# Attention scores alternating between the two PSUM banks of a head, with the maxima ahead of the other VectorE work of a step

**Profiler page.** One profiled execution on the slowest core, in us unless ns is written; L12 is line 12 of the kernel. 1 busy time (PEld: TensorE's weight loads), 2 busy tenths in 40 slices (PEclk: granted clock), 3 DMA queues, 4 the chain that ended last, 5 costly groups with the idle time before them and its releaser, 6 DMA issues.

```text
span 697.4 us, 12709 instructions
## 1 busy us (share of the span) xinstructions
PE 661.7 (95%) x4576; PEld 597.5 (86%) x4577; DVE 462.4 (66%) x1091; ACT 304.4 (44%) x704; POOL 289.6 (42%) x273
## 2 busy tenths in 40 slices
PE   5889899869999999999999999999999999999996
PEld 5776777659999999999899889988998998899885
DVE  3688887646888888858665476556655665666463
ACT  2777777506767776735132233223312331333120
POOL 4777777443222122205422552354245324532515
PEclk9999999989999999999999999999999999999999
DMA  6624425337677777720001110110011001100003
GB/s 205 231 88 169 161 73 175 111 114 257 215 235 246 240 247 236 242 91 30 31 18 45 61 51 12 60 61 32 30 61 61 31 31 60 61 31 1 1 0 137
DMA packets 30090, 73.98 MB, mean 106 GB/s; under 512 B 5584, under 2 KB 5584, under 8 KB 30032
## 3 DMA queue, kind: packets, MB, share of 16 engines
q1 hardware_dynamic: 28128, 66.84, 29.3%
q0 software_dynamic: 1584, 5.15, 2.1%
q10 hardware_dynamic: 320, 1.22, 0.6%
HBM read 65.64 MB, written 7.55 MB: 105 GB/s over the span
## 4 chain that ended last, share of the span: by engine, by line
PE 88%; issue 3%; DVE 3%; POOL 2%; DMA 1%; ACT 1%; SPq 0%; DVEq 0%; POOLq 0%; ACTq 0%
PE wide L1566 26%; PE bank L1536 16%; PE bank L1415 7%; PE wide L1536 6%; PE wide L1429 6%; PE bank L1352 4%; PE wide L1304 4%; PE bank L1336 3%; PE bank L1417 3%; PE wide L1431 3%; PE bank L1490 2%; PE bank L1319 2%; PE wide L1490 1%; PE bank L1279 1%; PE wide L1309 1%
## 5 line engine op out<-in xcount | busy, mean ns | idle before, releaser
L1257 DVE SCALAR_TENSOR_TENSOR acc<-wide,p,acc 128x512 f32<-128x512 f32 x135 | 101.4, 751 | 72.6 <-PE wide L1566 72.6
L567 POOL TENSOR_TENSOR bias<-cum_bc,cum_col 64x64 f32<-64x64 f32 (+4 forms) x80 | 57.7, 730 | 32.3 <-ACT probs L708 27.3
L636 POOL TENSOR_TENSOR wr1l<-stages,wr1h 128x1024 fp32r<-128x1024 f32 x8 | 19.2, 2401 | 103.3 <-ACT wr1h L785 103.3
L636 POOL TENSOR_TENSOR wr0l<-stages,wr0h 128x1024 fp32r<-128x1024 f32 x7 | 16.8, 2400 | 101.2 <-ACT wr0h L785 101.2
L948 DVE CUSTOM_DVE_ANT_0 bias<-wide,bias 64x64 f32<-64x64 f32 (+4 forms) x80 | 38.6, 484 | 29.7 <-PE wide L1309 22.1
L1566 PE MATMUL wide<-wr0h,hT0l 128*128 128x512 f32 x144 | 56.1, 389 | 0.0
L1566 PE MATMUL wide<-wr1h,hT1h 128*128 128x512 f32 x144 | 56.1, 389 | 0.0
L1566 PE MATMUL wide<-wr1h,hT1l 128*128 128x512 f32 x144 | 56.1, 389 | 0.0
L1566 PE MATMUL wide<-wr0h,hT0h 128*128 128x512 f32 x144 | 56.1, 389 | 0.0
L1566 PE MATMUL wide<-wr0l,hT0h 128*128 128x512 f32 x144 | 56.0, 389 | 0.0
L1566 PE MATMUL wide<-wr1l,hT1h 128*128 128x512 f32 x144 | 56.0, 389 | 0.0
(11 more groups left out here) (304 smaller groups left out, 2146.8 us busy)
## 6 DMA issues: line engine op xcount, KB each, us to landing
stages<-in_moe_w SPq DMA_DIRECT2D x96, 512.0 KB, 4.3
cum_bc<-cum_dram SPq DMA_DIRECT2D x6, 576.0 KB, 7.9
x_rows<-x_slots SPq DMA_DIRECT2D x7, 384.0 KB, 4.6
v_nat<-in_v SPq DMA_DIRECT2D x8, 320.0 KB, 3.1
q_raw<-in_q SPq DMA_DIRECT2D x8, 288.0 KB, 3.0
k_raw<-in_k SPq DMA_DIRECT2D x8, 288.0 KB, 3.7
cum_bc<-cum_dram ACTq DMA_DIRECT2D x2, 576.0 KB, 5.1
x_dram<-x_nat SPq DMA_DIRECT2D x1, 1024.0 KB, 5.8
```

Source lines behind the costliest of these rows:

```text
L567: g.tensor_tensor(bias[u % BIASES][0:R, 0:K], cum_bc[0:R, bass.ds((4 * odd + 2 * pl + hh) * S, K)], cum_col[0:R, i, bass.ds(it * 4 + (2 * ...
L636: g.tensor_tensor(wr[r % 2][1][:, W2AT:ROUND_W], stage[slot], wr[r % 2][0][:, W2AT:ROUND_W].bitcast(F32), ALU.subtract).then_inc(m["w2_lo" ...
L1257: ins = ve.scalar_tensor_tensor(out=acc[:, t, :], in0=y, scalar=p_, in1=acc[:, t, :], op0=ALU.mult, op1=ALU.add)
```

**Timings so far.**

| | before |
|---|---|
| median of three runs | 698.1 us |
| profiled execution, its own time | 699.29 us |
| its span | 697.4 us |
| PE busy | 661.7 us (95%) |
| DVE busy | 462.4 us (66%) |
| ACT busy | 304.4 us (44%) |
| POOL busy | 289.6 us (42%) |
| in 60 to 100 us: PE, DVE, ACT, POOL busy | 35.90, 31.50, 31.16, 28.98 us of 40 |
| the same stretch: granted clock, DMA share | 1.00, 0.34 |

**Task.**

```python
# attention: batch 2, 8 heads, 576 positions, head size 64
scores = (q @ k.T) / 8
cum = cumsum(maximum(s, 0))
scores = where(causal, -1e9, scores + minimum(-(cum[:, None] - cum[None, :]), 0))
attn = exp(scores - max(scores)); attn = attn / (sum(attn) + 1e-9)
x = (attn @ v) as 1152 rows x 512
# MoE 1: 8 experts, the one of the largest gate logit, 512 -> 1024 -> 512
x = gate * (maximum(x @ w1[e], 0) @ w2[e])
# MoE 2: all 4 experts, 512 -> 1024 -> 512, weighted by given probabilities
out = sum over e of p[e] * (maximum(x @ w1[e], 0) @ w2[e])
```

**Patch.** The scores of unit 2 go to the second bank of each head. Unit 4 does its second half of the keys (288 to 576, with the mask) first, in that second bank, and then the first half in the first bank; each half has a wait of its own. Units 2 and 3 and the first-done half of unit 4 wait for maxima two units back instead of one. On VectorE both maxima of a step come first, then the copy of the probabilities, the addition to the sums, the normalisation and the reciprocal. The splits of the next pair's q and k into high and low parts come one step earlier on ScalarE and VectorE.

```diff
-        def score_parts(K):
-            return ((0, 0, SPLIT), (512, SPLIT, S)) if K > 512 else ((0, 0, K),)
+        def score_parts(i):
+            if i == 4:
+                return (512, SPLIT, S), (0, 0, SPLIT)
+            return ((512 if i == 2 else 0, 0, KEYS[i]),)
...
# ScalarE, end of a step
+                if following is not None and n % NT == 0:
+                    q_high(*following)
                 if following is not None and n % NT == 1:
-                    q_high(*following)
-                if following is not None and n % NT == 2:
                     k_high(following[1])
...
# VectorE, a step
                 if n < PAIR_UNITS:
                     maximum(it, n, 0)
+                    maximum(it, n, 1)
+                if turn_u is not None:
+                    copy_probs(it, turn_u)
                 if sum_u is not None:
                     ve.tensor_scalar(sums_eps[sum_u % 2][0:R, :], ...
-                if n < PAIR_UNITS:
-                    maximum(it, n, 1)
-                if turn_u is not None:
-                    copy_probs(it, turn_u)
+                if out_u is not None:
+                    normalise(it, out_u)
                 if sum_u is not None:
                     ve.reciprocal(inv[sum_u % 2][0:R, :], sums_eps[sum_u % 2][0:R, :]).then_inc(m["inv_ready"], 1)
-                if out_u is not None:
-                    normalise(it, out_u)
+                if following is not None and n % NT == 1:
+                    q_low(*following)
                 if following is not None and n % NT == 2:
-                    q_low(*following)
-                if following is not None and n % NT == 3:
                     k_low(*following)
...
# TensorE, scores
-                if age(it, u, 1) is not None:
-                    pe.wait_ge(m["max_ready"], it * UNITS + 2 * u)
-                alone(pe)
-                for at, a0, a1 in score_parts(K):
+                for part, (at, a0, a1) in enumerate(score_parts(i)):
+                    lag = 2 if i in (2, 3) or (i == 4 and part == 0) else 1
+                    if age(it, u, lag) is not None:
+                        pe.wait_ge(m["max_ready"], it * UNITS + 2 * (u + 1 - lag))
+                    alone(pe)
                     for n, (st, mv) in enumerate(PASSES):
...
-                at, a0, a1 = score_parts(K)[-1]
+                at, a0, a1 = score_parts(i)[0]
```

More of the change, by code:

```diff
@@ L342, in moe_chain_kernel, with score_view @@
         PADS = 2 * (1 + NT)
-        def score_parts(K):
-            return ((0, 0, SPLIT), (512, SPLIT, S)) if K > 512 else ((0, 0, K),)
-        def score_view(hh, R, K):
-            if K > 512:
+        def score_parts(i):
+            if i == 4:
+                return (512, SPLIT, S), (0, 0, SPLIT)
+            return ((512 if i == 2 else 0, 0, KEYS[i]),)
+        def score_view(hh, i):
+            R, K = ROWS[i], KEYS[i]
+            if i == 4:
                 return wide[hh][0:R, :].rearrange("p (a k) -> p a k", a=2)[:, :, 0:SPLIT]
-            return wide[hh][0:R, 0:K]
+            at = score_parts(i)[0][0]
+            return wide[hh][0:R, at:at + K]
         def key_view(t, R, K):
@@ L947, in maximum @@
                 scored = key_view(bias[b], R, K)
-                ve.tensor_tensor_reduce(out=scored, in0=score_view(hh, R, K), in1=scored, scale=-1.0, scalar=3.0e38,
+                ve.tensor_tensor_reduce(out=scored, in0=score_view(hh, i), in1=scored, scale=-1.0, scalar=3.0e38,
                                         op0=ALU.add, op1=ALU.min,
```

**Outcome.** Run time went down by 1.3%.

The changed kernel took 689.85 us, median of four runs (689.28 to 690.14), against 698.62 us (697.92 to 700.87): a ratio of 0.9868, 95% interval 0.9843 to 0.9892, or 8.8 us less. The 698.62 us is the median of four runs of the kernel before, one more than the three behind 698.1 us. The ratios in this text are those of the record; the plain quotient of two medians differs from them by up to 0.0011. The profiled execution took 690.1 us.

The account below looks back on a forecast made before the run. TensorE was taken to set the attention's time. 1.54 - 0.45 - 0.1 = 1.0 us a pair, or 0.8 where GpSimd stretches VectorE, gave 6.4 to 8 us over 8 pairs, taken as 6.5: 691.6 us, between 688 and 697.

Parts of the forecast that it names:

- the gaps of TensorE are VectorE's: In the attention: TensorE's idle before the scores of unit 4 ends right where VectorE's second maximum of unit 3 ends.
- the 0.84 us before unit 4: TensorE's idle before unit 4's scores: half of them was to go ahead of the maxima, the addition behind them.
- the 0.50 us before unit 3: TensorE's idle before unit 3's scores in a pair of heads: the change was to take all 0.50 us away.
- a step with room: On VectorE: q's low part, 0.74 us, moves there; k's, 1.11 us, then stands before unit 3's maxima.
- the wait before the second half of unit 4: TensorE, second half of unit 4's scores: still waits for unit 3's maxima, put at 0.45 us a pair.
- A further 0.1 us: In a pair of heads: about 0.1 us that still goes to a wait for exponentials.
- 1.54: TensorE's idle us in a pair before the scores of units 3, 4 and the next 0: 0.50, 0.84 and 0.20.
- the first and last pairs gain less: Over 8 pairs, 6.4 to 8 us; 6.5 taken because the first and last pairs have other gaps.
- The other side: VectorE, 31.5 of 40 us busy, sets the pace; wait before unit 4's second half 1.6 us or more; slower 0.06.

**Why the prediction was right, and which of its steps were off.**

The forecast was 691.6 us, between 688 and 697, faster with a chance of 0.75. Measured were 689.85 us against 698.62 us, ratio 0.9868 (0.9843 to 0.9892).

**The main cause.** In the units with 320, 448 and 576 keys (units 2, 3 and 4) of the kernel before, VectorE worked without a rest from the first maximum of unit 2 to the last of unit 4, and TensorE's gaps in that part of a pair of heads were waits for this stretch, VectorE's queue. The change shortens the queue from 8.15 to 6.72 us and a pair from 15.00 to 13.80 us, as means over five pairs. In eight kernels with parts of the change put in or left out, queue and pair fall together: the queue by 1.43 us, the pair by 1.20 us, while the rest of the pair grows by 0.23 us. The last logits of the attention come 8.6 us earlier, and the kernel is 8.8 us faster. In the whole change TensorE is busy for 39.33 us of 40 in the middle of the attention, against 35.90; little of its idle time is left there.

**Right: the gaps of TensorE are VectorE's.** The prediction read from the trace that the 0.84 us before unit 4, which the profile puts down to issue, ends where the second maximum of unit 3 ends, behind an addition of 1.15 us. The kernel before with nothing but the additions to the sums left out (one in each unit) took 692.48 us in place of 699.19 us, ratio 0.9914 (0.9893 to 0.9936).

**Too much credit: the banks and the later waits.** The prediction booked the 0.50 us before unit 3 as gone because TensorE waits there for older maxima. With only the banks and the waits changed, a pair got 0.35 us shorter (14.65 us; 696.48 us in all): TensorE ran ahead and then stood 0.74 us before unit 0 and 0.32 us before a turned output. On top of VectorE's new order alone they gave nothing (14.69 against 14.67 us). On top of the new order and the earlier splits they take a pair from 14.04 to 13.80 us. The order and the splits without them had already brought the wait before unit 3 from 0.50 to 0.22 us. By whole runs that last step is 0.9900 against 0.9868, with intervals that overlap, so its size rests on the traces.

**Too little credit: the splits.** The change also forms the low parts of the next pair's q and k one step earlier on VectorE. The prediction let q's low part go to a step with room, and k's take its place, and drew nothing from it. Without the earlier splits the rest of the change took 696.7 us, 2.2 us less than before; with them 689.85 us. Alone they gave 2.6 us and the order alone 2.0 us, but order and splits together 7.2 us, more than the sum of the two. The traces show what goes with it: VectorE's instructions that meet GpSimd's grow. With the splits alone the addition of 128x2 elements still took 1.16 us between two maxima; with the order alone the low parts of q and k took 1.01 and 1.43 us before the next maxima, against 0.74 and 1.11 us. Each part takes one stall off the queue and leaves or lengthens the other; with both moved, the queue has a pause before unit 4 in which VectorE waits for TensorE (0.56 us with order and splits, 0.23 us in the whole change).

**In part luck: the number.** The gain was added up from banks, waits and order, with no term of its own for the splits. As far as its terms show, the same sum would have given about the same time for the change without the earlier splits, and that kernel took 696.7 us. Too much credit on one side and none on the other left the forecast 1.8 us from the measured time.

**Mis-sized: the wait before the second half of unit 4.** The first half of unit 4's scores was to go ahead of the maxima and the second to wait 0.45 us for them. In four of the five middle pairs the halves stand 0.42 to 0.44 us apart from start to start, against 0.13 us without a wait, so the wait is some 0.3 us; in the fifth it is 0.18 us. A further 0.1 us was set aside for a wait for exponentials; the profile lists no such wait of TensorE in these pairs. How the 0.45 us was worked out is not on record. The prediction's sum was 1.54 - 0.45 - 0.1 = 1.0 us a pair, taken as 6.5 us in all; measured were 1.20 us a pair and 8.8 us. Over the five middle pairs TensorE's idle time fell from 7.30 to 1.07 us (75.01 - 67.71 and 68.99 - 67.92), 1.25 us a pair, close to the 1.20 us. That the first and last pairs gain less was right: the last logits come 8.6 us earlier, not 8 x 1.20 = 9.6 us.

**The other side did not come.** The low part of k and the long addition were both to fall before the maxima of units 3 and 4, VectorE was to set the pace with a wait of 1.6 us before the second half, and the time was to be about 700 us. k's part did take 1.01 us ahead of unit 3's maxima, but the addition stood behind them (0.25 us), and the queue got shorter by 1.43 us.

**What to carry to other kernels.**

Find the longest stretch in which an engine never rests between two points where the bottleneck waits for it, and measure it from start to start, not by adding durations: instructions in a row overlap in the listing. Here k's low part is listed with 1.01 us and the maximum behind it begins 0.93 us after it, and two maxima of 0.61 us begin 0.54 us apart. Letting the bottleneck wait for older results mostly moves its gap while that stretch stays long. Take everything out of that stretch that nobody is waiting for: first the tiny instructions that take many times as long as elsewhere (the addition: 1.15 us here, 0.16 us there), then bulk work that fits where the engine idles. Such parts are worth trying together, since a stall taken away can come back in the next instruction: here two parts gave 2.6 and 2.0 us alone and 7.2 us together.

**What the runs showed of the hardware.**

**VectorE and GpSimd hold each other.** In the kernel before, the addition of 1e-9 to the sums between the maxima of the fourth unit starts at 68.30 us, takes 1.15 us for two elements a row, and ends at 69.45. GpSimd at that time:

```profile
68.28 1.14 POOL L567 TENSOR_TENSOR bias<-cum_bc,cum_col 128x576 f32<-128x576 f32 x1
```

It ends at 69.42. Where no GpSimd instruction is under way the same addition takes 0.16 us, as here in the changed kernel:

```profile
74.37 0.16 DVE L974 TENSOR_SCALAR sums_eps<-sums 128x2 f32 x1
```

The length of a held addition is what is left of GpSimd's instruction. In the changed kernel the additions of 0.45 and 0.25 us end at 78.11 and 81.12 us, and the GpSimd instructions under way end at 78.10 and 81.09 us. So the 0.25 us is where the addition happened to fall; what the new order gives is that no maximum of the same unit stands behind it. It goes the other way too: in the changed kernel GpSimd's bias of 128x448, 0.94 us at 77.16 us, began with q's low part at 74.82 us and took 1.55 us.

```profile
74.82 1.55 POOL L571 TENSOR_TENSOR bias<-cum_bc,cum_col 128x448 f32<-128x448 f32 x1 [1.23 <-ACT probs L712]
```

```profile
74.83 0.74 DVE L914 SCALAR_TENSOR_TENSOR qT1l<-q_raw,qT1h 128x576 fp32r<-128x576 f32 x1
```

The Trainium skill, page "SBUF — State Buffer", section "Who interferes with whom", says that VectorE and GpSimd share a pair of ports, and that a VectorE instruction in a 2-port mode (a `tensor_scalar` can be one), or one with two inputs in SBUF against a GpSimd read, blocks the other or is blocked for a whole instruction. The traces agree: 1.15 us against 0.16 us for the addition, 1.55 against 0.94 us for the bias. In which mode the addition ran, no trace shows. The listed starts do not settle who is held. In the kernel before, a GpSimd instruction of 128x256 listed 0.18 us ahead of q's low part (66.81 and 66.99 us) took 1.51 us in place of 0.72, and q's part its 0.74 us. With the additions left out, one listed 0.23 us ahead of k's low part (81.50 and 81.73 us) took 0.74 us, and k's part 1.12 us in place of 0.74.

**A faster warm-up that hardly showed.** Ahead of the attention TensorE runs 44 small matmuls. In the profiled run before they took 4.66 us, in that after 2.62 us, 106 and 60 ns each, with a granted clock of 1.00 (the level of 2.4 GHz) for the stretch from 11 to 13.5 us in both, so the granted clock does not show the difference. The change does not touch them; of the other six kernels four took 2.62 us and two 4.85 us. Why is not shown.

```profile
10.99 4.66 PE L1279 MATMUL bank<-mask,ident_bf 128*128 128x128 bf16 x44 [0.47 <-ACT cum_col L685]
```

```profile
11.02 2.62 PE L1282 MATMUL bank<-mask,ident_bf 128*128 128x128 bf16 x44 [0.47 <-ACT cum_col L689]
...
19.09 1.10 PE L1340 MATMUL bank<-ident,probs 128*128 128x128 f32 x4 [2.40 <-ACT probs L712]
```

The first scores then came 2.0 us earlier, 13.57 against 15.58 us, but TensorE then waited 2.40 us for exponentials, after ScalarE had stood 1.86 us for a weight piece still in transfer:

```profile
17.77 0.63 ACT L747 ACTIVATE w_even<-stages 128x512 fp32r<-128x512 f32 x1 [1.86 <-DMA stages<-in_moe_w]
```

The second pair began at 28.11 us against 28.59 us. So 0.5 us of the 9.2 us between the two spans lies ahead of the second pair, and is not shown to be the change's: in the five executions with 2.62 us the second pair began at 27.20 to 28.43 us, in the three with 4.66 or 4.85 us at 28.17 to 29.35 us.
